# Attention and routing of a mixture of experts: x rows stored ahead of v, the first expert's loads behind the stores, turned outputs in the banks of y, a shorter sum of places

**Profiler page.** One profiled execution on the slowest core, in us unless ns is written; L12 is line 12 of the kernel. 1 busy time (PEld: TensorE's weight loads), 2 busy tenths in 40 slices (PEclk: granted clock), 3 DMA queues, 4 the chain that ended last, 5 costly groups with the idle time before them and its releaser, 6 DMA issues.

```text
span 884.1 us, 26607 instructions
## 1 busy us (share of the span) xinstructions
PE 846.9 (96%) x10769; PEld 777.7 (88%) x10770; DVE 465.4 (53%) x775; ACT 379.3 (43%) x735; POOL 210.3 (24%) x212
## 2 busy tenths in 40 slices
PE   5779999998899999999999999999999999999997
PEld 4679999986799999999998899899899899899897
DVE  6669999998944424432443931631631631631620
ACT  4558888777434323422443811521521621521520
POOL 3123333310178444534453000001001001001001
PEclk9999999999799999999999999999999999999999
DMA  8257777782245445354546110010010010000000
GB/s 301 80 208 257 263 270 260 256 291 93 80 132 202 165 142 174 131 157 147 172 131 168 36 45 27 0 44 27 0 44 27 0 44 27 0 9 27 1 10 27
DMA packets 44097, 98.94 MB, mean 112 GB/s; under 512 B 11232, under 2 KB 30944, under 8 KB 40096
## 3 DMA queue, kind: packets, MB, share of 16 engines
q1 hardware_dynamic: 39056, 85.98, 28.1%
q0 software_dynamic: 3776, 11.36, 4.2%
q10 hardware_dynamic: 1232, 1.15, 0.4%
HBM read 83.70 MB, written 14.79 MB: 111 GB/s over the span
## 4 chain that ended last, share of the span: by engine, by line
PE 77%; DVE 5%; DMA 3%; issue 3%; SPq 1%; ACT 1%; DVEq 0%; POOL 0%; ACTq 0%; POOLq 0%
PE h_banks L1487 23%; PE y_banks L1497 23%; PE h_banks L1449 13%; PE y_banks L1468 13%; DMA x_rows<-xs 3%; PE yt L405 1%; PE xt_ps L1423 1%; DVE A L717 1%; SPq L189 1%; PE ms L367 1%; DVE RK L670 1%; PE ms L439 1%; DVE R L670 0%; PE ms L379 0%; ACT St L566 0%
## 5 line engine op out<-in xcount | busy, mean ns | idle before, releaser
L1487 PE MATMUL h_banks<-yT,W 128*128 128x512 f32 x864 | 202.6, 395 | 0.0
L1497 PE MATMUL y_banks<-W,g 128*128 128x384 f32 x1152 | 200.8, 334 | 0.0
L1497 PEld LDWEIGHTS y_banks<-W,g 128*128 128x128 f32 x1152 | 200.0, 188 | 0.6
L1487 PEld LDWEIGHTS h_banks<-yT,W 128*128 128x128 f32 x864 | 161.8, 187 | 39.2 <-issue 0.2
L1566 ACT ACTIVATE relu<-h_banks 128x512 f32<-128x512 f32 x96 | 57.7, 601 | 237.2 <-PE h_banks L1487 237.2
L1449 PE MATMUL h_banks<-xT,W 128*128 128x432 f32 x576 | 115.7, 362 | 1.1 <-ACT xT L1517 1.1
L1468 PE MATMUL y_banks<-h,W 128*128 128x432 f32 x576 | 116.5, 359 | 0.0
L1449 PEld LDWEIGHTS h_banks<-xT,W 128*128 128x128 f32 x576 | 109.7, 191 | 5.8 <-issue 1.2
L1468 PEld LDWEIGHTS y_banks<-h,W 128*128 128x128 f32 x576 | 106.8, 188 | 4.5
L1393 POOL DMA_INDIRECT out<-stage,ids_now x24 | 23.4, 977 | 354.1 <-DVE stage L1661 354.1
L1643 DVE TENSOR_TENSOR relu<-relu 128x512 f32<-128x512 f32 x96 | 66.4, 692 | 70.8 <-ACT g L1570 70.1
(11 more groups left out here) (174 smaller groups left out, 978.2 us busy)
## 6 DMA issues: line engine op xcount, KB each, us to landing
stage<-in_w SPq DMA_DIRECT2D x15, 1536.0 KB, 7.0
V<-in_vs SPq DMA_DIRECT2D x16, 1296.0 KB, 8.0
RK<-in_rkw SPq DMA_DIRECT2D x15, 1160.0 KB, 5.2
y_columns<-y_sb SPq DMA_DIRECT2D x8, 648.0 KB, 3.8
x_rows<-xs SPq DMA_DIRECT2D x32, 144.0 KB, 6.9
yb<-y_columns SPq DMA_DIRECT2D x5, 768.0 KB, 4.3
stage<-in_w_in SPq DMA_DIRECT2D x2, 1536.0 KB, 6.4
stage<-in_w_out SPq DMA_DIRECT2D x2, 1536.0 KB, 6.9
```

What stands on the lines that cost most here:

```text
L1487: ins = pe.matmul(h_ps[f % BANKS][:], w_in_of[wp][:, f // NF1, k, f % NF1 * P:(f % NF1 + 1) * P], yT[yp][:, k, :], start=(k == 0 and i == ...
L1497: ins = pe.matmul(y_ps[s % 2][:, 0:X], g[gp][:, f, s * P:(s + 1) * P], w_out_of[wp][:, f, :], start=(f == 0 and i == 0), stop=(f == NF2 - ...
```

**Old kernel.**

| what | value |
|---|---|
| times, median of 3 | 883.35 us (883.31 to 884.91) |
| the profiled execution | 885.93 us, span 884.1 us |
| TensorE busy | 846.9 us, 96% of the span |
| VectorE busy | 465.4 us, 53% |
| ScalarE busy | 379.3 us, 43% |
| chain that ended last | PE 77%, DVE 5%, DMA 3%, issue 3% |
| stores x_rows<-xs | 32 issues, 144.0 KB each, 6.9 us to landing |
| V<-in_vs | 16 issues, 1296.0 KB each, 8.0 us to landing |
| RK<-in_rkw | 15 issues, 1160.0 KB each, 5.2 us to landing |

**Task.**

```python
def _attn_ref(r, k, v, w, u):              # 4 batches, 8 heads, 768 tokens, 48 columns
    state = np.zeros((B, H, D, D))
    for t in range(S):
        kt, vt, rt, wt = (k[:, :, t], v[:, :, t], r[:, :, t], w[:, :, t])
        cur = np.einsum('bhd,bhe->bhde', u[None] * kt, vt)
        y[:, :, t] = np.einsum('bhd,bhde->bhe', rt, state + cur)
        state = wt[:, :, :, None] * state + np.einsum('bhd,bhe->bhde', kt, vt)
    return y

def _moe_ref(x, w_gate, w_output_gate, w1, w2):   # 3072 tokens, 8 experts, the best one for each token
    logits = x @ w_gate
    e_idx = np.argmax(logits, axis=1)
    probs = softmax(logits)
    gate_w = probs[np.arange(N), e_idx]
    eom = 1.0 / (1.0 + np.exp(-(x @ w_output_gate)))
    for e in range(E):
        mask = e_idx == e
        h = np.maximum(x[mask] @ w1[e], 0.0)
        out[mask] = gate_w[mask, None] * eom[mask, e, None] * (h @ w2[e])
    return out

def _moe2_ref(x, w_in, w_out):             # 384 -> 2048 -> 384
    r = np.maximum(x @ w_in, 0.0)
    return (r * r) @ w_out

x = _attn_ref(r, k, v, w, u).transpose(0, 2, 1, 3).reshape(B * S, H * D)
return _moe2_ref(_moe_ref(x, ...), ...)
```

**Change tried.** SyncE stores xs before it loads the v of the same half step, and loads both halves of the first expert behind the last such store. The turned outputs go to the banks of y (`yt`) instead of those of the turned K (`ms`); with that the wait for the copy into xs moves from the turning of K to the products inside the chunk. ScalarE copies y before it moves K of level 5, and VectorE scales r of level 0 earlier. In routing the expert's base is added to the places before they are picked, so that one reduction and one addition go. TensorE's idle products in routing write another bank.

```diff
             for o in range(2, 4):
                 rk_free(pair(n, o))
                 load_rk(pair(n, o + 2))
+                if o == 3:
+                    store_x(pair(n, 1), n)
                 v_free(pair(n, o - 2))
                 load_v(pair(n, o))
-            store_x(pair(n, 1), n)
 ...
         for o in range(2, 4):
             rk_free(pair(last, o))
             sp.sem_inc(rk_loaded[o % 2], 16)
-            load_half(sp, stage, o - 2, (w1, w2)[o - 2][0], staged)
+            if o == 3:
+                store_x(pair(last, 1), last)
             v_free(pair(last, o - 2))
             load_v(pair(last, o))
-        store_x(pair(last, 1), last)
+        for half in range(2):
+            load_half(sp, stage, half, (w1, w2)[half][0], staged)
...
             pe.wait_ge(k_moved[p.s][5], p.twos + 1)
-            if before is not None:
-                pe.wait_ge(xs_ready[before.s], before.twos + 1 + LEAD)
...
-        def within(p, l):
+        def within(p, l, before=None):
             if p is None:
                 return
+            if before is not None:
+                pe.wait_ge(xs_ready[before.s], before.twos + 1 + LEAD)
+                pe.sem_inc(carrier, 1)
...
-                ins = pe.matmul(ms[:, at:at + TURN], yT[:, odd, i // 2 * P:(i // 2 + 1) * P], turn[p.s][:, odd * GATED:odd * GATED + TURN],
+                ins = pe.matmul(yt[:, at:at + TURN], yT[:, odd, i // 2 * P:(i // 2 + 1) * P], turn[p.s][:, odd * GATED:odd * GATED + TURN],
...
-            within(z, 0)
+            within(z, 0, zz)
...
-                return bass.AP(ms, even, [[2 * 512, P], [512 + odd - even, 2], [TURN, CP], [1, cols]])
+                return bass.AP(yt, even, [[2 * 512, P], [512 + odd - even, 2], [TURN, CP], [1, cols]])
...
             scale_r(x1)
+            copy_yt(z, zz)
             move_k(y, 5)
-            copy_yt(z, zz)
...
             scale_k(y, 3)
+            scale_r(x, 0)
             scale_k(x, 0)
             scale_r(y, 3)
             mask_scores(y, 3)
-            scale_r(x, 0)
...
-        vec.tensor_tensor(bases[:], over(tiles_before[:], [P, E, TILES]), one_hot, ALU.mult)
+        link(vec.scalar_tensor_tensor(out=place[:], in0=over(tiles_before[:], [P, E, TILES]), scalar=float(SLOTS), in1=place[:],
+                                      op0=ALU.mult, op1=ALU.add))
         link(vec.tensor_tensor(place[:], place[:], one_hot, ALU.mult))
-        vec.tensor_reduce(col["base"][:], by_group(bases[:]), AX.X, ALU.add)
         link(vec.tensor_reduce(col["pos"][:], by_group(place[:]), AX.X, ALU.add))
...
-        link(vec.scalar_tensor_tensor(out=pos, in0=col["base"][:], scalar=float(SUB * P), in1=pos, op0=ALU.mult, op1=ALU.add))
```

More of the change, by code:

```diff
@@ L884, in routing @@
     lg = sb("lg", [P, TILES, 2 * E])
-    names = ("mx", "first", "zs", "ssum", "en", "scale", "pos", "tile", "base", "part", "row")
+    names = ("mx", "first", "zs", "ssum", "en", "scale", "pos", "tile", "part", "row")
     col = {n: sb("c_" + n, [P, TILES]) for n in names}
@@ L888, in routing @@
     hot = sb("hot", [P, E, TILES], F32R)
-    upto, place, bases = (sb(n, [P, E, TILES]) for n in ("upto", "place", "bases"))
+    upto, place = (sb(n, [P, E, TILES]) for n in ("upto", "place"))
     used, fits = sb("used", [P, E, MAX_PER_EXPERT]), sb("fits", [P, E, MAX_PER_EXPERT])
@@ L901, in routing @@
     found, empty = sb("found", [P, PARTS]), sb("empty", [P, PARTS])
-    cnt_ps, tot_ps, first_ps, _, tab_ps, idle_ps = (ctx.enter_context(nc.psum_tensor(n, [P, 512], F32))
-                                                 for n in ("cnt_ps", "tot_ps", "first_ps", "unused_ps", "tab_ps", "idle_ps"))
+    cnt_ps, tot_ps, first_ps, _, tab_ps, _, idle_ps = (ctx.enter_context(nc.psum_tensor(n, [P, 512], F32))
+                                                 for n in ("cnt_ps", "tot_ps", "first_ps", "unused_ps", "tab_ps", "unused_ps2", "idle_ps"))
     step = sem("route_step")
```

**Forecast.** Attention was taken as bound by a TensorE, ScalarE and VectorE loop of about 10.6 us per pair, routing by VectorE's chain. Gains of 1.75 + 1.4 + 0.5 + 0.7 = 4.35 us took 883.35 to 879.0 us, range 876.8 to 881.3.

**Effect.** Run time went up by 0.65%.

The change made the kernel slower: 890.91 us (median of 6, 889.89 to 894.13) against 884.38 us beside it (6 runs, 883.31 to 887.2), a ratio of 1.0065 with a 95% interval of 1.0043 to 1.0087. The profiled execution after took 889.91 us (span 888.1 us), near the low end of its runs, and the one before 885.93 us, above its median; so the two traces differ by 4.0 us of span where the medians differ by 6.5 us.

What follows compares the result with a forecast made beforehand.

Steps and rivals of the forecast that it cites:

- the term for the small waits: Attention loop: stores ahead of v land before the copy into xs needs them, ending three smaller waits; 0.5 us gained.
- the gain in the last step: End of attention: no store behind an expert's half, so 1.75 us of idle and about 1.4 us of slow products go.
- the other orders on VectorE and ScalarE: Attention loop: the reordering moves work inside idle stretches and should bring nothing.
- Forecast were 0.7 us: Routing, VectorE chain: a 0.63 us reduction and 0.20 us addition go, a linked product costs about 0.1 us; 0.7 us gained.
- The rival named: Attention: v behind the store delays the xs copy half a microsecond every second step, first experts' halves late; about 886 us; slower 0.04.

**Why the prediction was wrong.**

**The main cause.** The forecast was 879.0 us, 4.35 us faster; measured were 890.91 us against 884.38 us, slower by 0.65%. What made it slower is that the four stores of x are issued ahead of v's load. With the stores put back behind v, and all else of the change kept, the kernel took 880.79 us against 885.05 us. With this order as the only change to the kernel before it took 895.7 us against 885.05 us. So the order costs 10 to 11 us, and the rest of the change is a gain of about 4 us.

**The step that failed** is the term for the small waits. The prediction gave the order a gain of 0.5 us in the steps of the attention loop that store x, because the store would land before the copy into xs asks for it, and noted only that v now lands last and part of the waits may return. As far as the waits show, both came about, since with the change the copy's waits named v's gates and no store. But the size was wrong, and with it the sign: these steps lost 8.48 us. The copy waits for the later of two transfers, the last store and v with its gates, and these stand in one queue. Turning their order did not take the wait away, it gave it to the other one and made it longer: counted from the issue of RK, the copy began after 10.90 us before and after 12.59 us with the change (means of five of these steps), 1.7 us later. The wait had moved behind the turning of K, which takes 0.88 us, and that hid a part; for the rest TensorE sat idle, 6.0 us in six steps where it had been 0.8 us, and these steps grew from 64.73 to 73.21 us in sum. Of the 8.48 us, 5.2 us are this idle time and 1.24 us slow products behind one of the waits; the rest is about the 0.3 us by which in each of the six steps the second part of the products began later behind the first (2.56 us instead of 2.25 us in five of them), while VectorE waited for the first. A gain of the size of those 0.5 us came without the order: in the trace with the stores put back behind v, the six steps with a store and the six between them took 127.50 us instead of 128.13 us.

**Why v is later and not merely last.** V was issued 3.69 us behind RK instead of 0.60 us, and 576 KB of stores lie ahead of it. When 96 KB instead of 576 KB went ahead of v, with the same wait, the same four issues and a second buffer for xs, the kernel took 883.59 us: 7.3 of the 10.1 us came back. The second buffer alone would not have ended the waits, since all six of them named the gates. So it is chiefly the bytes in front, and part of what they do shows in the issue: V's own took 0.37 us there instead of 1.52 us, and was through 4.28 us behind the issue of RK instead of 5.21 us (one step of each). About 3 us are left, 0.9 us of them in the last step of attention, where that kernel makes eight issues ahead of v instead of four for the same bytes; how the rest divides between the wait, the issues ahead of v and the four more behind it was not tried. The Trainium skill says in "DMA: Bandwidth & Descriptors", section "Queues, rings and completion order", that each DMA engine takes the descriptors of a ring in order; the 7.3 us that came back agree with it. What the transfers moved in 12 us of one step with a store, in 40 slices (GB/s) that begin 0.34 us ahead of the issue of RK, shows the same queue at work. First the kernel before:

```profile
GB/s 0 0 0 0 217 124 217 217 309 433 433 464 464 402 309 409 446 449 484 346 449 276 449 276 346 104 415 214 211 283 305 369 369 336 167 105 10 0 0 155
```

And the kernel after:

```profile
GB/s 0 0 0 0 217 93 155 186 433 464 278 402 371 371 309 312 244 324 346 328 341 434 295 273 242 408 346 311 415 346 449 346 449 247 292 149 77 108 42 126
```

Before, slices 13 to 25 moved 393 GB/s in the mean and the queue ran dry at slice 38. After, the same slices moved 322 GB/s, and it was still moving a trickle in slices 37 to 39. The bytes are the same; with the stores between the loads, and v issued 3.1 us later, they take longer. That the mixture of loads and stores itself moves less is not shown: with 96 KB ahead of v the same slices moved 330 GB/s, and there the copy began earlier all the same.

**The clock made one step worse.** In one of the six steps with a store TensorE sat idle for 1.79 us, and the products behind it took 2.78 us instead of 1.54; that step took 14.04 us where the others took 11.7 to 12.1. The granted clock from 80 to 100 us was 0.91 of full speed in the mean, where it was 1.00 before, as part of this stretch ran at the lower of the two levels (1.2 and 2.4 GHz). A wait of TensorE in this loop is thus paid twice at times: with the order as the only change, one of seven waits of 1.41 to 2.04 us had such products behind it (2.81 us), the other six did not. The prediction used this when it priced the gain in the last step, and not when it priced the loss in the others.

**What was right.** The last step of attention was forecast to give 1.75 us of idle time and about 1.4 us of slow products, 3.15 us; it went from 13.64 to 10.36 us, a gain of 3.28 us, and to 10.35 us with the stores of the loop put back. Here the copy waited behind an expert's half of 1536 KB in the same queue, and that half moved behind the store; this part was not put back alone. That the other orders on VectorE and ScalarE bring nothing was not tested alone; the steps without a store changed by 0.47 us in six.

**What stays open in routing.** Forecast were 0.7 us. From the first sum of logits to the row table VectorE's chain went from 10.70 to 10.06 us in the traces (222.03 - 211.33 and 226.07 - 216.01), so the operations themselves gave 0.6 us. Whether that reaches the end is not shown. From the first sum to the expert's second tile the kernel before took 59.31 us, but the run with the old routing and only the order changed 58.32 us; with the new routing the changed kernel took 58.53 us, 58.23 us with the stores put back and 58.50 us with 96 KB ahead of v. The two runs with the old routing differ by more than the forecast gain. Behind the row table the matmuls of the second table took 234 ns each in the run with the stores put back (24 in 5.62 us) and 147 ns in the old routing with the order changed (6 in 0.88 us); in these runs the granted clock from 220 to 240 us was 0.74 and 0.91.

**The rival named.** The slower ending that the prediction described, v held up behind the store in every second step, is what happened. It was priced at half a microsecond where 1.4 us per step with a store was measured, and had a chance of 0.04. The evidence for it was in the trace before: in five of these steps the copy already sat idle for the last of the transfers, 0.66 to 0.95 us each time, and began 10.90 us behind the issue of RK. When the consumer already waits for the queue, a transfer that goes ahead has to be paid for by the one behind it.

**What to carry to other kernels.**

When a wait is for the later of several transfers in one queue, putting one ahead only names another as the last; ask when the whole group ends, and what each issue ahead of the big load costs it. Such a turn pays where a transfer that nobody waits for soon stands in front, as the expert's half did in the last step, and not among transfers that the same consumer needs. A wait that goes is worth its idle time and the slow clock behind it, and a wait that comes costs the same.

**What the runs showed of the hardware that was not expected.**

Stores of 31 partitions at a time (139.5 KB each) held SyncE for 18.47 us for four, against 1.8 to 3.2 us for four stores of 32 partitions (144 KB each), and the kernel took 1052.44 us. The Trainium skill, "DMA: Bandwidth & Descriptors", section "Why a DMA increments its semaphore by 16 and not by 1", says that the number of engines used is the largest up to 16 that divides the slowest dimension above one of both access patterns, which would be one for 31. The trace agrees: while these stores ran, from 70 to 82 us, the mean busy share of the 16 DMA engines was 0.07, about one engine in sixteen, and 23 GB/s were moved.

The issue of a load on SyncE is not a constant. V's issue took 0.33 us in the kernel before and 1.35 to 1.52 us in three of the six steps where it followed the four stores at once; in the other three it took 0.38 to 0.55 us, and there the stores' own issues had taken 2.7 to 3.2 us instead of 2.1 to 2.4 us.
